# A two-layer MoE chain on one core: the order of VectorE's steps in a stage, and a wait of GpSimd

## The chip, the cores and the metric

The kernel runs on one core of a Trainium2 chip. The metric is the device time of one execution in microseconds, as the median of several runs. Five engines work at the same time, each through its own list of instructions in order: TensorE (PE, matrix products), VectorE (DVE), ScalarE (ACT, functions of one input), GpSimd (POOL) and SyncE (SP, which issues transfers). They meet through semaphores. SBUF is the memory that all engines share, PSUM holds the results of TensorE.

## The reference

```python
w = softmax(weight_gen)                       # over 7 taps, for each token and each of 8 heads
x = sum over taps of w * x shifted by 0..6    # 8192 tokens, 192 columns, "mixing"
gate = 1 / (1 + exp(-(x @ w_gate)))           # 192 -> 1536
x = (gate * (x @ w_val)) @ w_out              # layer 1, back to 192
h = x @ w_in                                  # layer 2, 192 -> 2048
P = a0 + a1*h + a2*h*h + a3*h*h*h
Q = 1 + |b0|*|h| + |b1|*h*h
out = (P / (Q + 1e-6)) @ w_out2               # 2048 -> 192
```

All values are float32. The big products run on values that are split into a high and a low part.

## The kernel before, in words

The 8192 tokens are cut into 17 chunks: 15 of 512 tokens and a first and a last one of 256. A chunk passes through mixing (GpSimd, 13 instructions: products with a tap, L900 and L904, and sums, L909), layer 1 in 12 column blocks `m` and layer 2 in 16 column blocks `n`, which go in pairs `p`. Work on different chunks is interleaved in *stages*: one turn of the loop over `k` does three blocks of layer 1 (`m = 3k` and the next two) and two pairs of layer 2 (`p = 2(k - OFF2)` and `p + 1`, OFF2 = 5), so that four stages make one chunk. Stages differ by k % 4 in what else they hold: the mixed block is turned into columns at 2 and its halves are subtracted at 3 (`x_turn`, `x_low`); the same is done with the result of layer 1 at 0 and 1 (`y_turn`, `y_low`); the softmax of a later chunk has steps in 1, 2 and 3. The last block that GpSimd mixes is done at k = 62, and the tail begins at k = 69 (`TAIL_AT`).

Each engine has its own loop over `k`, and the order inside a stage is written out by hand. In a stage:

- TensorE follows a list of units (`QUARTER`): three blocks of layer 1 and two pairs of layer 2, whose results alternate between two double banks of PSUM, and between them the second products of both layers (`out1`, `out2`; L536). A product may begin when the instruction that empties its bank is done (`wait_banks`): the first pair of layer 2 in a stage (L461, `ring<-yt,in_w`) takes the bank of block `m + 1`, which the gate of that block on VectorE empties; the second pair takes that of `m + 2`.
- ScalarE makes the sigmoid of each block of layer 1 (L741), and for each block of layer 2 the absolute value, the square (L754, L755) and the first linear term (L747); for a whole stage also a reciprocal square root and its square (L769, L776).
- GpSimd adds absolute value and square (`sum_of`, L1227), for the two pairs of the stage, and does up to four steps of mixing ahead of that; at k % 4 = 2 it is one step.
- VectorE multiplies sigmoid and value (`gated`, L1066, one input in PSUM), makes the numerators of four blocks (`numerators`, L1071 and L1075, one input in PSUM), and turns the reciprocal square root into the reciprocal of Q by a Newton step and multiplies: `newton_product` (L1089), `reciprocal` (L1096), `quotient` (L1105). These three read both inputs from SBUF, a whole pair at once (128 x 1024). The subtractions of `x_low` and `y_low` (L1026, L1049, L1052) and two steps of the softmax (L932, L944) also read two inputs from SBUF.

A quotient releases `out2` on TensorE (`s_g`), the `terms` on ScalarE that write over its buffers three pairs later, and in the kernel before also GpSimd: ahead of the mixing of a stage it waits until quotient `p - 3` is done, which is the second one that VectorE makes in that stage.

Of the kernel before, what the change touches and what calls it, by code (L numbers as in the profile page):

```python
# [39 lines left out]
OFF2 = 5  # L40
# [4 lines left out]
def moe_kernel(nc, x, weight_gen, w_gate, w_val, w_out1, w_in, w_out2, coef_a, coef_b, out):  # L45
# [22 lines left out]
    TURNED = range(EARLY + 1, NCH - 1)  # L68
    assert all(BLOCKS[c] == J for c in TURNED)

    def turned(c):

        return min(max(c - EARLY, 0), len(TURNED))
# [4 lines left out]
    def tokens(j):  # L78
        return BLOCKS[j] * P
# [4 lines left out]
    TAIL_AT = 4 * NCH + 1  # L84
# [32 lines left out]
    with ExitStack() as ctx:  # L117
# [3 lines left out]
        def sem(name):  # L121
            return ctx.enter_context(nc.semaphore(name))
# [5 lines left out]
        def bank(u, i, half=0):  # L128
            j = i // F1 if u == "1" else 2 * i // F2 if u == "2" else i
            return ring[place[u, i] % 2][:, half, 0:tokens(j)]  # L130
# [45 lines left out]
        def den(n, count=1):  # L176
            return slots(n % 8, count, n // F2)

        def sqr(n, count=1):
            return slots(8 + n % 8, count, n // F2)  # L180

        def num(n, count=1):
            return slots(16 + n % (2 * NPAIRS), count, n // F2)

        def u(m):
            return u1[m % NU][:, 0:tokens(m // F1)]
# [102 lines left out]
        s_g = sem("g_ready")  # L289
# [10 lines left out]
        def wait(eng, s, value):  # L300
            if value > 0:
                eng.wait_ge(s, value)
# [610 lines left out]
        def _(dve):  # L913
# [115 lines left out]
            def y_turn(j):  # L1029
                if j not in TURNED:  # L1030
                    return
                dve.wait_ge(s_out1, 2 * F1 * (j + 1))

                if j - 1 in TURNED:
                    dve.wait_ge(s_y_written, 64 * turned(j - 1))
                else:
                    dve.wait_ge(s_yT, j - turned(j - 1))
                for h in range(2):
                    nc.vector.transpose(y_stage.rearrange("p (b n r) -> p b n r", n=J, r=32)[:, :, 2 * h:2 * h + 2, :],
                                        acc1[:, h, 0:2 * D].rearrange("p (n b c) -> p b n c", n=2, c=32)  # L1040
                                        ).then_inc(s_y_turn, 1)

            def y_low(j):
                if not 0 <= j < NCH:
                    return
                dst, n = yt[j % 2], tokens(j)
                dve.wait_ge(s_yh, 2 * j + 1)
                if j in TURNED:
                    nc.vector.tensor_tensor(dst[1][:, :], dst[1][:, :].bitcast(F32), dst[0][:, :].bitcast(F32),  # L1049
                                            ALU.subtract).then_inc(s_y, 1)  # L1050
                    dve.wait_ge(s_yh, 2 * j + 2)
                    nc.vector.tensor_tensor(dst[3][:, :], dst[3][:, :].bitcast(F32), dst[2][:, :].bitcast(F32),  # L1052
                                            ALU.subtract).then_inc(s_y, 1)
                    return
                nc.vector.tensor_tensor(dst[1][:, 0:n], bank("Y", j, 0), dst[0][:, 0:n].bitcast(F32),
                                        ALU.subtract).then_inc(s_y, 1)
                dve.wait_ge(s_yh, 2 * j + 2)
                nc.vector.tensor_tensor(ys[1][:, 0:n // 2], bank("Y", j, 1)[:, 0:n // 2],
                                        ys[0][:, 0:n // 2].bitcast(F32), ALU.subtract).then_inc(s_y, 1)

            def gated(m):
                if not 0 <= m < N1:
                    return
                dve.wait_ge(s_val, m + 1)
                dve.wait_ge(s_sig, m + 1)
                nc.vector.tensor_tensor(u(m), bank("1", m, 1), u(m), ALU.mult).then_inc(s_u, 1)  # L1066
# [11 lines left out]
            def numerators(p):  # L1078
                if not 0 <= p < N2 // 2:
                    return  # L1080
                for n in (2 * p, 2 * p + 1):
                    quadratic(n)
                    cubic(n)

            def newton_product(p):
                if not 0 <= p < N2 // 2:
                    return
                dve.wait_ge(s_t, p // 2 + 1)
                nc.vector.scalar_tensor_tensor(out=den(2 * p, 2), in0=den(2 * p, 2), scalar=Q_CONST,  # L1089
                                               in1=sqr(2 * p, 2), op0=ALU.add, op1=ALU.mult).then_inc(s_e, 1)  # L1090

            def reciprocal(p):
                if not 0 <= p < N2 // 2:
                    return
                dve.wait_ge(s_e, p + 1)
                nc.vector.scalar_tensor_tensor(out=den(2 * p, 2), in0=den(2 * p, 2), scalar=2.0,  # L1096
                                               in1=sqr(2 * p, 2), op0=ALU.subtract, op1=ALU.mult,
                                               reverse0=True).then_inc(s_r[p % 2], 1)

            def quotient(p):  # L1100
                if not 0 <= p < N2 // 2:
                    return
                dve.wait_ge(s_r[p % 2], p // 2 + 1)
                dve.wait_ge(s_t3, 2 * p + 2)
                nc.vector.scalar_tensor_tensor(out=num(2 * p, 2), in0=num(2 * p, 2), scalar=coef[:, 0:1],  # L1105
                                               in1=den(2 * p, 2), op0=ALU.add, op1=ALU.mult).then_inc(s_g, 1)
# [18 lines left out]
            for k in range(OFF2):  # L1125
                m = 3 * k
# [39 lines left out]
            for k in range(OFF2, TAIL_AT):  # L1166
                m, p = 3 * k, 2 * (k - OFF2)
                gated(m)
                newton_product(p - 3)
                reciprocal(p - 3)  # L1170
                if k % 4 == 1 and k // 4 - 1 in TURNED:
                    y_low(k // 4 - 1)
                if k % 4 == 3 and k // 4 + 1 in TURNED:
                    x_low(k // 4 + 1)
                quotient(p - 3)
                gated(m + 1)
                if k % 4 == 0:
                    y_turn(k // 4 - 1)
                gated(m + 2)
                if k % 4 == 0 and k // 4 - 1 not in TURNED:  # L1180
                    y_low(k // 4 - 1)
                if k % 4 == 1:
                    for step in range(2, 6):
                        soft(k // 4 + 2, step)
                if k % 4 == 2:
                    x_turn(k // 4 + 1)
                    soft(k // 4 + 3, 0)
                if k % 4 == 3:
                    if k // 4 + 1 not in TURNED:
                        x_low(k // 4 + 1)  # L1190
                    soft(k // 4 + 3, 1)
                numerators(p)
                numerators(p + 1)
                newton_product(p - 2)
                reciprocal(p - 2)
                quotient(p - 2)
            for k in range(TAIL_AT, NK):
                p = 2 * (k - OFF2)
                if k == TAIL_AT:
# [12 lines left out]
        @block.gpsimd  # L1212
        def _(pool):
            pool.dma_start(coef[:, 0:4], coef_a.partition_broadcast(P)).then_inc(s_coef, 16)
            pool.dma_start(coef[:, 4:6], coef_b.partition_broadcast(P)).then_inc(s_coef, 16)
            nc.gpsimd.memset(qconst[:, :], Q_CONST)
            nc.gpsimd.memset(tiny[:, :], 1e-30)
            nc.gpsimd.memset(ident[:, :], 0.0).then_inc(s_ident, 1)
            pool.wait_ge(s_ident, 1)
            nc.gpsimd.affine_select(out=ident[:, :], in_=ident[:, :], compare_op=ALU.not_equal, fill=1.0,  # L1220
                                    base=0, pattern=[[-1, P]], channel_multiplier=1).then_inc(s_ident, 1)

            def sum_of(p):
                if not 0 <= p < N2 // 2:
                    return
                pool.wait_ge(s_abs, 2 * p + 2)
                nc.gpsimd.tensor_tensor(den(2 * p, 2), den(2 * p, 2), sqr(2 * p, 2), ALU.add).then_inc(s_q, 1)  # L1227

            for k in range(4 * EARLY - 5, TAIL_AT):
                c, part = divmod(k + 5, 4)  # L1230
                p = 2 * (k - OFF2)
                wait(pool, s_g, p - 2)
                for step in range(4):
                    if c < NCH and 4 * part + step < MIXES:
                        mix(pool, c, 4 * part + step)
                sum_of(p)
                sum_of(p + 1)
            for p in range(LATE_PAIR, N2 // 2):
                sum_of(p)
# [26 lines left out]
```

## Time and profile before

| what | us |
|---|---|
| median of 3 runs | 1498.42 (1498.38 to 1501.44) |
| the profiled execution, its own time | 1499.59 |
| its span on the engines | 1497.8 |
| PE busy (share of the span) | 1350.9 (90%) |
| DVE busy | 1124.6 (75%) |
| ACT busy | 1104.5 (74%) |
| POOL busy | 626.9 (42%) |
| mean granted clock of TensorE, of full speed | 0.962 |

Busy time is summed over the whole span, so it doesn't tell which engine the others wait for; that is read from the waits and from one stage on the timeline. Instructions of one engine overlap a little at their ends (VectorE: by some 0.08 us), so an instruction's end, and not its length, is what is compared with the next. An instruction that waits for something that no semaphore shows counts as busy and looks longer.

### The profile page before, as it was taken

To read this page: it belongs to the slowest core of one execution; us is meant where nothing else is said; L and a number is where in the kernel's file an instruction comes from. 1 tells how busy PE (TensorE), PEld (TensorE's weight loads), DVE (VectorE), ACT (ScalarE), POOL (GpSimd) and SP (SyncE) were. 2 spreads that over 40 slices of the span, in tenths; PEclk is the share of its full clock that TensorE was granted. 3 is DMA by queue.
4 is the path that set the end of the run, shared out by engine and by line. 5 is a ranking of instruction groups with operands and counts; after the bars stand their busy time and mean duration, and the time that the engine had idled before them with its cause. 6 is when DMAs were issued, how large, how long until landed. Compare 5 with 4: busy or idle time off the path is not lost.

```text
span 1497.8 us, 31609 instructions
## 1 busy us (share of the span) xinstructions
PE 1350.9 (90%) x13368; PEld 1189.4 (79%) x13368; DVE 1124.6 (75%) x1396; ACT 1104.5 (74%) x1445; POOL 626.9 (42%) x341
## 2 busy tenths in 40 slices
PE   6899899999999999999999999999999999988877
PEld 5688787887887878888888888888888888877765
DVE  7667778777778767777877877877776876676686
ACT  4378787877777876777867777787777786677765
POOL 0545453544544363463445445354454434222221
PEclk9999999999999999999999999999999999999989
DMA  8100202111021110102011021201101011000000
GB/s 222 38 31 16 61 15 66 26 36 37 19 66 26 52 40 11 56 26 66 26 52 40 1 66 26 66 26 41 33 16 63 26 47 36 1 12 25 12 8 17
DMA packets 46926, 58.00 MB, mean 39 GB/s; under 512 B 4928, under 2 KB 35010, under 8 KB 46784
## 3 DMA queue, kind: packets, MB, share of 16 engines
q1 hardware_dynamic: 46576, 55.75, 12.7%
q8 instruction: 105, 1.72, 0.5%
q14 instruction: 37, 0.30, 0.1%
q10 hardware_dynamic: 144, 0.23, 0.1%
q0 software_dynamic: 64, 0.00, 0.0%
HBM read 37.87 MB, written 16.52 MB: 36 GB/s over the span
## 4 chain that ended last, share of the span: by engine, by line
DVE 33%; ACT 26%; PE 23%; issue 17%; ACTq 0%; POOL 0%; POOLq 0%; DVEq 0%
DVE work L1089 10%; ACT work L747 9%; ACT work L755 8%; DVE work L1096 7%; PE acc L536 7%; ACT work L754 7%; PE ring L461 6%; DVE u L1066 5%; PE ring L466 5%; PE ring L478 4%; DVE work L1075 3%; DVE work L1071 3%; DVE work L1105 2%; DVE xt L1026 1%; ACT work L769 1%
## 5 line engine op out<-in xcount | busy, mean ns | idle before, releaser
L1227 POOL TENSOR_TENSOR work<-work 128x1024 f32<-128x1024 f32 (+1 forms) x136 | 306.8, 2256 | 329.5 <-ACT work L755 329.4
L536 PE MATMUL acc<-out_w,work 64*128 64x192 f32 x4096 | 409.1, 327 | 9.1 <-DVE work L1105 6.1
L1071 DVE TENSOR_TENSOR work<-ring,work 128x512 f32<-128x512 f32 (+1 forms) x272 | 179.5, 660 | 295.8 <-ACT work L747 295.8
L536 PEld LDWEIGHTS acc<-out_w,work 64*128 64x128 f32 x4096 | 354.5, 188 | 33.8 <-PE acc L536 8.6
L754 ACT ACTIVATE work<-ring,coef 128x512 f32<-128x512 f32 (+1 forms) x272 | 186.7, 686 | 245.3 <-PE ring L482 211.9
L536 PE MATMUL acc<-out_w,u 64*128 64x192 f32 x3072 | 317.8, 331 | 1.2
L909 POOL TENSOR_TENSOR mixed<-mixed,prod 128x768 f32<-128x768 f32 (+1 forms) x90 | 160.2, 1780 | 345.8 <-DVE work L1105 342.1
L536 PEld LDWEIGHTS acc<-out_w,u 64*128 64x128 f32 x3072 | 275.7, 194 | 22.2 <-PE acc L536 5.1
L461 PE MATMUL ring<-yt,in_w 64*128 64x512 f32 (+1 forms) x408 | 132.2, 434 | 101.8 <-DVE u L1066 93.7
L747 ACT ACTIVATE work<-ring,coef 128x512 f32<-128x512 f32 (+1 forms) x272 | 214.8, 790 | 0.0
L1075 DVE SCALAR_TENSOR_TENSOR work<-work,coef,ring 128x512 f32<-128x512 f32 (+1 forms) x272 | 194.9, 716 | 9.5
L461 PE MATMUL ring<-xt,gate_w 64*128 64x512 f32 (+1 forms) x612 | 185.1, 408 | 13.9 <-DVE u L1066 12.8
L478 PE MATMUL ring<-xt,val_w 64*128 64x512 f32 (+1 forms) x612 | 193.8, 423 | 1.5
L482 PE MATMUL ring<-xt,gate_w 64*128 64x512 f32 (+1 forms) x612 | 193.8, 423 | 0.0
L741 ACT ACTIVATE u<-ring 128x512 f32<-128x512 f32 (+1 forms) x204 | 116.5, 571 | 98.9 <-PE ring L482 98.1
L755 ACT ACTIVATE work<-ring,coef 128x512 f32<-128x512 f32 (+1 forms) x272 | 187.6, 690 | 0.0
L461 PEld LDWEIGHTS ring<-yt,in_w 64*128 64x128 f32 x408 | 76.2, 205 | 139.9 <-DVE u L1066 118.8
L463 PE MATMUL ring<-xt,val_w 64*128 64x512 f32 (+1 forms) x612 | 185.1, 408 | 0.0
L1089 DVE SCALAR_TENSOR_TENSOR work<-work 128x1024 f32<-128x1024 f32 (+1 forms) x136 | 173.1, 1276 | 2.1 <-ACT work L776 2.1
L1105 DVE SCALAR_TENSOR_TENSOR work<-work,coef 128x1024 f32<-128x1024 f32 (+1 forms) x136 | 166.9, 1228 | 3.5
L468 PE MATMUL ring<-xt,rest_w 64*128 64x512 f32 (+1 forms) x612 | 166.8, 378 | 0.0
L466 PE MATMUL ring<-xt,rest_w 64*128 64x512 f32 (+1 forms) x612 | 166.8, 378 | 0.0
(102 smaller groups left out, 2862.5 us busy)
## 6 DMA issues: line engine op xcount, KB each, us to landing
window<-in_x_dram SPq DMA_DIRECT2D x14, 960.0 KB, 5.3
out_dram<-zsb SPq DMA_DIRECT2D x15, 384.0 KB, 2.5
x_turned<-blocks SPq DMA_DIRECT2D x52, 96.0 KB, 2.0
y_turned<-y_stage SPq DMA_DIRECT2D x52, 96.0 KB, 1.9
xt<-x_turned SPq DMA_DIRECT2D x13, 256.0 KB, 2.9
xt<-x_turned SPq DMA_DIRECT2D x26, 128.0 KB, 3.0
yt<-y_turned SPq DMA_DIRECT2D x13, 256.0 KB, 2.9
yt<-y_turned SPq DMA_DIRECT2D x26, 128.0 KB, 3.0
```

Source lines behind the costliest of these rows:

```text
L461: nc.tensor.matmul(bank_top, w_top[h][TOP, c_top], xs[TOP, 0:n], start=at == 0, stop=False, skip_group_check=True)
L466: top = nc.tensor.matmul(bank_top, w_rest[h][TOP, c_rest], xs[TOP, 0:n], start=False, stop=False, skip_group_check=True)
L478: top = nc.tensor.matmul(bank_low, w_low[h][TOP, c_low], xs[TOP, 0:n], start=False, stop=at == 2, skip_group_check=True)
L536: last = nc.tensor.matmul(dst, src[rows, b * P:(b + 1) * P], w[rows, i, :], start=i == 0 and half == 0 and n == 0, stop=i == last_i and ha ...
L747: nc.scalar.activation(num(n), bank("2", p, half), ACT.Identity, scale=coef[:, 3:4], bias=coef[:, 2:3]).then_inc(s_t1, 1)
L754: nc.scalar.activation(den(n), bank("2", p, half), ACT.Abs, scale=coef[:, 6:7])
L755: nc.scalar.activation(sqr(n), bank("2", p, half), ACT.Square, scale=coef[:, 8:9]).then_inc(s_abs, 1)
L1071: nc.vector.tensor_tensor(num(n), bank("2", n // 2, n % 2), num(n), ALU.mult).then_inc(s_t2, 1)
L1075: nc.vector.scalar_tensor_tensor(out=num(n), in0=num(n), scalar=coef[:, 1:2], in1=bank("2", n // 2, n % 2), op0=ALU.add, op1=ALU.mult).the ...
L1089: nc.vector.scalar_tensor_tensor(out=den(2 * p, 2), in0=den(2 * p, 2), scalar=Q_CONST, in1=sqr(2 * p, 2), op0=ALU.add, op1=ALU.mult).then_ ...
L1105: nc.vector.scalar_tensor_tensor(out=num(2 * p, 2), in0=num(2 * p, 2), scalar=coef[:, 0:1], in1=den(2 * p, 2), op0=ALU.add, op1=ALU.mult). ...
L1227: nc.gpsimd.tensor_tensor(den(2 * p, 2), den(2 * p, 2), sqr(2 * p, 2), ALU.add).then_inc(s_q, 1)
```

## The change

VectorE's order inside a stage is rewritten. The quotient of the first pair, which stood at the end of a stage, is made in the next one, behind its first gate. The second gate stands behind the newton step of the other pair (behind `y_low` and ahead of that newton step at k % 4 = 1), the third gate behind the reciprocal; `y_turn` keeps its place behind the second gate; `x_low` goes behind the third gate. One quotient is left over at the start of the tail and is made there. On GpSimd the wait for the quotients ahead of the mixing is taken out.

```diff
             for k in range(OFF2, TAIL_AT):
                 m, p = 3 * k, 2 * (k - OFF2)
                 gated(m)
-                newton_product(p - 3)
+                quotient(p - 4)
+                if k % 4 == 1:
+                    if k // 4 - 1 in TURNED:
+                        y_low(k // 4 - 1)
+                    gated(m + 1)
+                    newton_product(p - 3)
+                else:
+                    newton_product(p - 3)
+                    gated(m + 1)
+                if k % 4 == 0:
+                    y_turn(k // 4 - 1)
                 reciprocal(p - 3)
-                if k % 4 == 1 and k // 4 - 1 in TURNED:
-                    y_low(k // 4 - 1)
+                gated(m + 2)
                 if k % 4 == 3 and k // 4 + 1 in TURNED:
                     x_low(k // 4 + 1)
                 quotient(p - 3)
-                gated(m + 1)
-                if k % 4 == 0:
-                    y_turn(k // 4 - 1)
-                gated(m + 2)
                 if k % 4 == 0 and k // 4 - 1 not in TURNED:
                     y_low(k // 4 - 1)
...
                 numerators(p + 1)
                 newton_product(p - 2)
                 reciprocal(p - 2)
-                quotient(p - 2)
+            quotient(2 * (TAIL_AT - OFF2) - 4)
             for k in range(TAIL_AT, NK):
...
             for k in range(4 * EARLY - 5, TAIL_AT):
                 c, part = divmod(k + 5, 4)
                 p = 2 * (k - OFF2)
-                wait(pool, s_g, p - 2)
                 for step in range(4):
```

## Rows read from the trace of the kernel before

**Rows 1.** The waits: engine, line, releaser: us in total, times, longest us.
```profile
POOL mixed L909 <- DVE work L1105: 342.1, 42, 9.1
PE ring L461 <- DVE u L1066: 106.5, 64, 2.7
```

**Rows 2.** Timeline of PE: start us, us, instruction, count, [idle before <-releaser].
```profile
727.41 0.49 PE L461 MATMUL ring<-yt,in_w 64*128 64x512 f32 x1 [1.15 <-DVE u L1066]
...
730.25 0.39 PE L461 MATMUL ring<-yt,in_w 64*128 64x512 f32 x1
...
749.43 0.79 PE L461 MATMUL ring<-yt,in_w 64*128 64x512 f32 x1 [2.24 <-DVE u L1066]
```

**Rows 3.** Timeline of DVE, the stage of kind 0 that begins at 718.49.
```profile
717.74 0.75 DVE L1075 SCALAR_TENSOR_TENSOR work<-work,coef,ring 128x512 f32<-128x512 f32 x1
718.40 1.46 DVE L1089 SCALAR_TENSOR_TENSOR work<-work 128x1024 f32<-128x1024 f32 x1
...
722.96 1.21 DVE L1089 SCALAR_TENSOR_TENSOR work<-work 128x1024 f32<-128x1024 f32 x1
...
726.67 0.68 DVE L1066 TENSOR_TENSOR u<-ring,u 128x512 f32<-128x512 f32 x1
...
728.23 0.65 DVE L1066 TENSOR_TENSOR u<-ring,u 128x512 f32<-128x512 f32 x1
732.45 0.69 DVE L1071 TENSOR_TENSOR work<-ring,work 128x512 f32<-128x512 f32 x1 [3.56 <-ACT work L747]
```

**Rows 4.** Timeline of DVE, the stage of kind 1 from 739.41 to 762.88.
```profile
738.66 0.75 DVE L1075 SCALAR_TENSOR_TENSOR work<-work,coef,ring 128x512 f32<-128x512 f32 x1
...
748.69 1.28 DVE L1066 TENSOR_TENSOR u<-ring,u 128x512 f32<-128x512 f32 x2
...
762.13 0.75 DVE L1075 SCALAR_TENSOR_TENSOR work<-work,coef,ring 128x512 f32<-128x512 f32 x1
```

**Rows 5.** Stretches: from:to us, PE, PEld, DVE, ACT, POOL busy, PEclk, DMA share, GB/s.
```profile
718.00:739.00 21.00, 19.85 (x206) 17.77 (x206) 16.10 (x20) 18.24 (x24) 11.56 (x7) 1.00 0.17 45
739.00:763.00 24.00, 21.76 (x210) 19.33 (x208) 19.21 (x25) 16.70 (x20) 12.08 (x7) 0.93 0.01 1
```

**Rows 6.** Timeline of ACT, the second sigmoid of the stage of kind 0.
```profile
724.16 0.60 ACT L741 ACTIVATE u<-ring 128x512 f32<-128x512 f32 x1
```

**Rows 7.** Timelines of POOL and DVE where a SBUF step meets GpSimd's work.
```profile
716.38 2.39 POOL L1227 TENSOR_TENSOR work<-work 128x1024 f32<-128x1024 f32 x1 [1.29 <-ACT work L755]
...
704.41 1.54 POOL L900 TENSOR_TENSOR mixed<-window,mixw 128x768 f32<-128x768 f32 x1 [9.13 <-DVE work L1105]
705.91 1.69 POOL L904 TENSOR_TENSOR prod<-window,mixw 128x768 f32<-128x768 f32 x1
...
705.45 0.75 DVE L932 TENSOR_TENSOR mixw<-mixw,top 128x224 f32<-128x224 f32 x1
```

**Rows 8.** Timelines of DVE and POOL in the tail: two newton steps with and without company.
```profile
1458.86 2.36 DVE L1089 SCALAR_TENSOR_TENSOR work<-work 128x512 f32<-128x512 f32 x2
...
1467.13 1.29 DVE L1089 SCALAR_TENSOR_TENSOR work<-work 128x512 f32<-128x512 f32 x2
...
1459.23 1.45 POOL L1227 TENSOR_TENSOR work<-work 128x512 f32<-128x512 f32 x1 [4.26 <-ACT work L755]
```

**Rows 9.** Timeline of POOL: a sum of the mixing, full and half size.
```profile
726.83 1.84 POOL L909 TENSOR_TENSOR mixed<-mixed,prod 128x768 f32<-128x768 f32 x1 [8.06 <-DVE work L1105]
...
1238.72 1.00 POOL L909 TENSOR_TENSOR mixed<-mixed,prod 128x384 f32<-128x384 f32 x1
```

**Rows 10.** Timelines of DVE and SP, and the page's DMA issues (median us to landing last).
```profile
773.09 0.98 DVE L1004 STREAM_TRANSPOSE blocks<-mixed 128x768 f32<-128x768 f32 x1 [0.75 <-POOL mixed L909]
...
778.94 0.59 SPq L352 DMA_DIRECT2D window<-in_x_dram  x1
...
window<-in_x_dram SPq DMA_DIRECT2D x14, 960.0 KB, 5.3
```

**Rows 11.** Timeline of PE behind the last mixing: the same product of layer 2.
```profile
1346.23 0.56 PE L461 MATMUL ring<-yt,in_w 64*128 64x512 f32 x1 [2.07 <-DVE u L1066]
```

## The prediction, made before the change was run

> **What bounds the kernel now.** I read the waits first, then one period of four stages on each engine's timeline, then the clock. A stage is one turn of the loop over `k`; its kind is k % 4, and I count time inside a stage from t = 0, the end of the last numerator (L1075) of the stage before.
>
> The waits name one place where TensorE loses time: the first product of layer 2 (call it 2A) waits for a gate, 106.5 us in 64 waits [rows 1]. Its bank is free only when `gated(m + 1)` has read it. The timeline of PE shows two sizes, 1.15 us in stages of kind 0 and 2 and 2.24 us in kinds 1 and 3 [rows 2]. In front of that gate VectorE is busy without a hole from t = 0: newton, reciprocal, quotient, gate, and the three again [rows 3]. The gate ends at 727.35 - 718.49 = 8.86 in kinds 0 and 2; in kinds 1 and 3, with two subtractions more, at 749.37 - 739.41 = 9.96 [rows 4]. From 2A the loop closes: TensorE, ScalarE's terms, numerators, t = 0. So a stage is chain plus a rest: 20.92 us = 8.86 + 12.06, and 762.88 - 739.41 = 23.47 us = 9.96 + 13.51 [rows 3, 4]. The rests differ by 1.45 us: after the wait of 2.24 us the matmul of 2A takes 0.79 us instead of 0.49 [rows 2], and the stage's mean clock is 0.93 instead of 1.00, part of it at the lower level of 1.2 GHz [rows 5]. A microsecond off this VectorE chain is a microsecond off the stage, until the wait is used up, and where a wait of 2.24 us goes, 1.45 us of clock comes back with it. The four kinds together take 2 x (20.92 + 23.47) = 88.8 us.
>
> **The order of VectorE's steps.** Ahead of `gated(m + 1)` the kernel now runs six SBUF steps (two each of newton, reciprocal, quotient); after the change newton, reciprocal, gate, quotient, newton: four. An SBUF step takes (726.67 - 722.96) / 3 = 1.24 us [rows 3], so by itself this takes 2.5 us off the chain, 3.7 us in kind 3, where the two subtractions also go behind the gate. `gated(m + 2)` keeps five steps ahead of it (six now); the product that reads its bank follows 2A by 730.25 - 727.41 = 2.84 us [rows 2], so that gate may end up to 2.8 us after the first. The quotient moved to the next stage costs nothing: TensorE reads it half a stage later, and VectorE has 3.56 us idle ahead of the numerators to end the longer chain in [rows 3]. `y_turn` keeps its place behind `gated(m + 1)` in kind 0, and its DMAs go as much later as that gate does; their reader is a stage away. ScalarE's second sigmoid ends at 724.76, t = 6.27 [rows 6], before any gate below.
>
> **GpSimd's wait.** It costs 342.1 us of GpSimd's time at L909 alone [rows 1], none of it on the path. What it did was keep the mixing out of VectorE's SBUF steps. In kinds 0, 1 and 3 a stage mixes four times, in kind 2 once; without the wait the first mix stands directly behind the sum of the stage before, which ends at 718.77, t = 0.28 [rows 7]: exactly where VectorE's chain begins.
>
> Do the two disturb each other? Three readings say yes. The newton behind the sum takes 1.46 us, not 1.21, and ends 1.09 us after the sum does [rows 3, 7]. A subtraction of 224 elements (L932) meets a mix that ends at 705.95 and ends at 706.20; the next mix, dispatched at 705.91, before the first was over, takes 1.69 us and not 1.54 as its like did, that is 1.40 from 706.20 [rows 7]. So a waiting VectorE step goes ahead of the next GpSimd instruction. In the tail two newtons that take 1.29 us together without company take 2.36 with a sum that is dispatched at 1459.23 while the first runs; the sum ends at 1460.68, the pair 0.54 after it [rows 8]. So a waiting GpSimd instruction goes ahead of the next VectorE step. They take turns, one whole instruction each. A gate beside a mix (728.23) takes 0.65 us, a numerator beside a sum (717.74) its 0.75 [rows 3, 7, 9]: only VectorE steps with both inputs in SBUF take part.
>
> The Trainium skill ("SBUF — State Buffer", section "SBUF: two separate sides") has this as an exclusive lock on a port pair for a whole instruction, and its rule for VectorE with two SBUF inputs speaks against this change. The page leaves open who is next when both queue. Were GpSimd to step back each time, the sum would be the first rival's; by the turns of [rows 8] it is the one below.
>
> **The walk.** Terms: a step behind a GpSimd instruction 1.09 us, otherwise 1.24; a subtraction of 512 columns 0.54; a gate 0.60 (1.28 us for two, 0.68 for one [rows 3, 4]); a product mix (L900, L904) 1.40 from the port's release, a sum mix (L909) 1.84 - 0.14 = 1.70 [rows 7 to 9].
>
> Kind 0 (sum, product, sum, product): newton ends 1.37; mix 3.07; reciprocal 4.16; mix 5.56 with the first gate beside it; quotient 6.65; mix 8.35; newton 9.44; `gated(m + 1)` 10.04. That is 1.18 later than 8.86. (The second gate: turn 0.9, reciprocal 12.1, gate 12.7, within the 2.84.) TensorE's wait grows to 2.33 us, over the size at which kinds 1 and 3 lose clock now: between +1.18 and +1.18 + 1.45.
>
> Kind 1, as kind 0 to 8.35; subtraction 8.89; mix 10.29; subtraction 10.83; gate 11.43 against 9.96: +1.47. The wait of 3.71 loses clock as now.
>
> Kind 2, one mix: newton 1.37; mix 3.07; reciprocal 4.16; gate 4.76; quotient 6.00; newton 7.24; gate 7.84 against 8.86: -1.02, of 1.15 that can be had.
>
> Kind 3: its first mix needs the new rows of x. They are fetched behind the turn of the mixed block (774.07), issued at 778.94 and there some 5.3 later, 10.17 after the turn [rows 10]. In kind 2 the turn would end at t = 11.9, so the rows come at 22.07, which is 2.17 of a kind 3 that begins 19.90 after kind 2. By then reciprocal holds the port to 2.61; mix 4.01; quotient 5.10; mix 6.50; newton 7.59; gate 8.19 against 9.96: -1.77. The wait falls from 2.24 to 0.47 and the clock's 1.45 comes back: -3.2.
>
> A period: 1.18 + 1.47 - 1.02 - 3.2 = -1.6 us, or -0.1 if kind 0 loses clock. I take the middle, -0.85, since 2.33 is hardly over 2.24. Twelve periods with full mixes (k = 11 to 58): -10 (-1 to -19).
>
> The last block's mixes are half as large (1.00 us for 1.84 [rows 9]); in k = 59 to 62 the same walk gives gates at 6.8, 7.7, 8.4, 7.0, so kinds 0 and 2 win their 1.15, kind 3 its 2.24 + 1.45, kind 1 1.56 + 1.45: -9. From k = 63 there is no mixing, and TensorE's wait of 2.07 there [rows 11] can be had: about -2 in five stages, -10 (-5 to -12). In the five stages before k = 11 the mixes are the same and VectorE's steps half as long; from nothing to kind 0's 1.18 in each, an estimate of +3 (0 to +6). Sum -26, from the profiled execution's 1499.59 us (span 1497.8) 1473.6. The median of the runs is 1.2 us lower: 1472, and as I rounded the gains up, **1473 us**; this case alone holds 1464 to 1487, short of its ends together (-40 and -9).
>
> **Rivals.**
> Turns aren't taken (chance 0.10): a VectorE step in the queue always beats GpSimd. Then the gate ends at 1.37 + 1.24 + 0.60 + 1.24 + 1.24 + 0.60 = 6.3 in every kind, all waits go, and a period loses 2 x (1.15 + 2.24 + 1.45) = 9.7: with thirteen periods, -10 for the end and +3, 1365 us. For it: L932 went ahead of a mix [rows 7]. Against: the two newtons [rows 8].
>
> The first mix slips in ahead of the newton (0.12): it stands ready behind its sum without a gap. Kind 0 then has its four mixes ahead of the gate, 11.44, and certainly loses clock; kind 1 has four already. A period is -0.1 + 1.40 = +1.3, +16 in twelve; with -9, -10 and +3 this is no change, 1498 us. Against: L932 again.
>
> The port decides against it (0.25; slower): the rows of x are there when kind 3 begins, so its four mixes meet the chain from the start, and each wait of 2 us costs clock. Newton 1.37, mix 2.77, reciprocal 3.86, mix 5.26, quotient 6.35, mix 8.05, newton 9.14, gate 9.74: -0.22, and a wait of 2.02 that keeps its clock loss. A period is +1.18 + 1.45 + 1.47 - 1.02 - 0.22 = +2.9, +35 in twelve, less 16: 1517 us. It turns on whether the rows land before the newton's end at 1.37 and whether 2.0 to 2.3 us of waiting still costs what 2.24 does. For it: kind 0's 2.33 is over that size. Against: the landing at 2.17, which needs a transfer 0.8 us faster.
>
> The forecast has 0.53. A measurement of this kernel tells about 0.2%, 3 us, from no change. Faster: nearly all of the forecast, the first rival, a part of the second: 0.63. Same: 0.12. Slower: the third, 0.25. The range takes in the forecast, the second rival and the nearer half of the third: 1440 to 1515.
>
> **What would show it.** After: newtons and quotients (L1089, L1105) lengthened to 2.5 to 3 us in kinds 0 and 1, with a mix between each two; mixes starting at the sum's end; 2A's wait near 2.3, 3.7, 0.1 and 0.5 us by kind; one or two half-clock stretches per four stages where there are two now; gates at 0.68 still. Wrong, if VectorE's steps keep 1.24 us beside the mixes (first rival), if the wait in kind 3 is near 2 us (third), or if kind 2 doesn't shorten to 19.9 us: then something other than this gate held TensorE.

## The result, and the profile after

The changed kernel takes 1479.51 us (median of 4 runs, 1478.90 to 1480.17) against 1498.88: a ratio of 0.9867, 95% interval 0.985 to 0.9885. The forecast was 1473 us. The profiled execution has a span of 1478.3 us.

The page's groups by line show what the engines paid (last columns: busy us, mean ns | idle us before), first before and then after:

```profile
L909 POOL TENSOR_TENSOR mixed<-mixed,prod 128x768 f32<-128x768 f32 (+1 forms) x90 | 160.2, 1780 | 345.8 <-DVE work L1105 342.1
L1089 DVE SCALAR_TENSOR_TENSOR work<-work 128x1024 f32<-128x1024 f32 (+1 forms) x136 | 173.1, 1276 | 2.1 <-ACT work L776 2.1
```

```profile
L909 POOL TENSOR_TENSOR mixed<-mixed,prod 128x768 f32<-128x768 f32 (+1 forms) x90 | 228.8, 2542 | 3.7
L1096 DVE SCALAR_TENSOR_TENSOR work<-work 128x1024 f32<-128x1024 f32 (+1 forms) x136 | 228.1, 1678 | 2.8
L1089 DVE SCALAR_TENSOR_TENSOR work<-work 128x1024 f32<-128x1024 f32 (+1 forms) x136 | 211.0, 1554 | 2.1 <-ACT work L776 2.1
```

The same work now takes longer on both engines, and GpSimd no longer idles ahead of the mixing's sums. (It still waits for ScalarE ahead of the sums of layer 2, L1232, the old L1227.)

VectorE's timeline in a stage of kind 0 (t = 0 at 809.10) answers to [rows 3]:

```profile
809.01 1.47 DVE L1089 SCALAR_TENSOR_TENSOR work<-work 128x1024 f32<-128x1024 f32 x1
810.51 2.74 DVE L1096 SCALAR_TENSOR_TENSOR work<-work 128x1024 f32<-128x1024 f32 x1
813.17 0.68 DVE L1066 TENSOR_TENSOR u<-ring,u 128x512 f32<-128x512 f32 x1
813.77 1.97 DVE L1105 SCALAR_TENSOR_TENSOR work<-work,coef 128x1024 f32<-128x1024 f32 x1
815.66 2.85 DVE L1089 SCALAR_TENSOR_TENSOR work<-work 128x1024 f32<-128x1024 f32 x1
818.43 0.68 DVE L1066 TENSOR_TENSOR u<-ring,u 128x512 f32<-128x512 f32 x1
```

GpSimd's timeline of the same stage:

```profile
807.00 2.39 POOL L1232 TENSOR_TENSOR work<-work 128x1024 f32<-128x1024 f32 x1 [1.29 <-ACT work L755]
809.35 2.81 POOL L909 TENSOR_TENSOR mixed<-mixed,prod 128x768 f32<-128x768 f32 x1
812.24 2.42 POOL L904 TENSOR_TENSOR prod<-window,mixw 128x768 f32<-128x768 f32 x1
814.73 2.69 POOL L909 TENSOR_TENSOR mixed<-mixed,prod 128x768 f32<-128x768 f32 x1
817.51 2.41 POOL L904 TENSOR_TENSOR prod<-window,mixw 128x768 f32<-128x768 f32 x1
```

The two lists are to be read as one. Sum to 809.39, newton to 810.48, mix to 812.16, reciprocal to 813.25, mix to 814.66, quotient to 815.74, mix to 817.42, newton to 818.51: every end on one engine stands about 1.09 us (VectorE), 1.41 us or 1.68 us (GpSimd) behind the end on the other. The first mix is dispatched at 809.35, before the sum has ended, and the waiting newton still goes first. The second gate ends at t = 10.01; the walk had 10.04. A gate is 0.68 us long as ever.

TensorE's waits at the first product of layer 2, in two stages of kind 0 and one of kind 1:

```profile
819.17 0.50 PE L461 MATMUL ring<-yt,in_w 64*128 64x512 f32 x1 [2.25 <-DVE u L1066]
842.64 0.79 PE L461 MATMUL ring<-yt,in_w 64*128 64x512 f32 x1 [3.67 <-DVE u L1066]
...
906.12 0.49 PE L461 MATMUL ring<-yt,in_w 64*128 64x512 f32 x1 [2.25 <-DVE u L1066]
```

Over the whole span L461's waits for a gate are 84.2 us in 52 waits, where [rows 1] has 106.5 in 64. Both figures also hold first products of layer 1 (`ring<-xt`, the same line); the first product of layer 2 alone has 75.5 us in 44 waits now and had 93.7 in 58. The stretches of the span, before and then after, cut at the ends of numerators (k = 11, 59, 63 and 69 begin there): length, busy time of PE, PEld, DVE, ACT and POOL, granted clock, then DMA's share and GB/s.

```profile
0.00:163.94 163.94, 144.34 (x1441) 119.53 (x1443) 113.86 (x179) 103.96 (x174) 64.91 (x48) 0.99 0.28 78
163.94:1227.54 1063.60, 981.49 (x9680) 875.07 (x9678) 813.39 (x971) 811.76 (x1011) 491.33 (x253) 0.96 0.13 39
1227.54:1316.30 88.76, 82.02 (x812) 73.02 (x810) 63.52 (x75) 63.91 (x80) 31.06 (x22) 0.96 0.06 16
1316.30:1438.64 122.34, 101.78 (x1047) 88.82 (x1043) 88.74 (x108) 91.59 (x120) 28.47 (x13) 0.93 0.06 17
```

```profile
0.00:164.85 164.85, 143.32 (x1441) 118.92 (x1443) 122.33 (x179) 104.26 (x175) 68.08 (x48) 1.00 0.28 78
164.85:1230.42 1065.57, 981.94 (x9680) 866.30 (x9678) 957.31 (x971) 811.93 (x1010) 607.86 (x253) 0.96 0.13 38
1230.42:1310.40 79.98, 79.05 (x812) 70.53 (x810) 68.58 (x76) 64.39 (x82) 40.40 (x22) 1.00 0.09 27
1310.40:1419.13 108.73, 97.44 (x1047) 84.86 (x1043) 87.65 (x109) 91.09 (x120) 28.45 (x13) 0.97 0.07 20
```

The 48 stages with full mixes, 71% of the span, gained nothing (+2.0 us). All of the gain is in the four stages whose mixes are half as large in the kernel itself (-8.8) and the six without any (-13.6); what follows is the same to 0.01 us.

### The profile page after: what moved, and what is told of

Same layout as the page of the kernel before. It is cut to its first block, busy times and chain, and to the rows that moved or that the text cites. A ratio compares the mean times of both kernels' runs of the same rounds, so it can differ in the third digit from the quotient of the medians.

```text
span 1478.3 us, 31560 instructions
## 1 busy us (share of the span) xinstructions
PE 1343.0 (91%) x13368; PEld 1173.5 (79%) x13368; DVE 1281.0 (87%) x1396; ACT 1104.9 (75%) x1445; POOL 755.9 (51%) x341
## 4 chain that ended last, share of the span: by engine, by line
PE 31%; DVE 29%; ACT 21%; issue 15%; DMA 3%; SPq 1%; ACTq 0%; POOL 0%; POOLq 0%; DVEq 0%
PE acc L536 12%; DVE work L1089 7%; PE ring L461 6%; ACT work L747 6%; DVE work L1105 6%; ACT work L755 5%; PE ring L478 5%; PE ring L466 5%; ACT work L754 5%; DVE u L1066 4%; DVE work L1075 3%; DVE work L1071 3%; DVE yt L1052 2%; ACT work L769 1%; DMA xt<-x_turned 1%
## 5 line engine op out<-in xcount | busy, mean ns | idle before, releaser
L1232 POOL TENSOR_TENSOR work<-work 128x1024 f32<-128x1024 f32 (+1 forms) x136 | 307.5, 2262 | 608.9 <-ACT work L755 608.9
L536 PEld LDWEIGHTS acc<-out_w,u 64*128 64x128 f32 x3072 | 272.6, 192 | 22.0 <-PE acc L536 5.1
L909 POOL TENSOR_TENSOR mixed<-mixed,prod 128x768 f32<-128x768 f32 (+1 forms) x90 | 228.8, 2542 | 3.7
L1096 DVE SCALAR_TENSOR_TENSOR work<-work 128x1024 f32<-128x1024 f32 (+1 forms) x136 | 228.1, 1678 | 2.8
L1089 DVE SCALAR_TENSOR_TENSOR work<-work 128x1024 f32<-128x1024 f32 (+1 forms) x136 | 211.0, 1554 | 2.1 <-ACT work L776 2.1
L461 PE MATMUL ring<-yt,in_w 64*128 64x512 f32 (+1 forms) x408 | 127.9, 422 | 84.2 <-DVE u L1066 75.5
L461 PE MATMUL ring<-xt,gate_w 64*128 64x512 f32 (+1 forms) x612 | 184.9, 408 | 19.5 <-DVE work L1075 9.6
L904 POOL TENSOR_TENSOR prod<-window,mixw 128x768 f32<-128x768 f32 (+1 forms) x90 | 191.9, 2132 | 5.9
L1105 DVE SCALAR_TENSOR_TENSOR work<-work,coef 128x1024 f32<-128x1024 f32 (+1 forms) x136 | 191.9, 1412 | 0.1
L461 PEld LDWEIGHTS ring<-yt,in_w 64*128 64x128 f32 x408 | 75.2, 202 | 121.6 <-DVE u L1066 99.5
```

Of the source, the lines that this page charges most:

```text
L461: nc.tensor.matmul(bank_top, w_top[h][TOP, c_top], xs[TOP, 0:n], start=at == 0, stop=False, skip_group_check=True)
L536: last = nc.tensor.matmul(dst, src[rows, b * P:(b + 1) * P], w[rows, i, :], start=i == 0 and half == 0 and n == 0, stop=i == last_i and ha ...
L909: nc.gpsimd.tensor_tensor(flat, flat, prod[:, 0:n, :].rearrange("p j d -> p (j d)"), ALU.add).then_inc(s_mix, 1)
```

## Experiments

The theory under test (A): VectorE's steps with two SBUF inputs and GpSimd's instructions take turns, so that the order of the gates won much and the removed wait gave it away. The rivals to it stand with each expectation. Mean length of a stage from k = 15 to 58, 11 of each kind, from the numerators' ends on VectorE's timeline, and the time at the lower level of the clock in these 44 stages:

| run | median us | ratio to before (95%) | kind 0 | 1 | 2 | 3 | sum | half clock, us |
|---|---|---|---|---|---|---|---|---|
| before | 1497.4 to 1498.9 | | 20.92 | 23.52 | 20.92 | 23.52 | 88.88 | 75.1 |
| the change | 1479.51 | 0.985 to 0.9885 | 22.32 | 25.26 | 19.73 | 21.32 | 88.64 | 64.8 |
| order alone | 1446.95 | 0.9647 to 0.9676 | 21.67 | 22.77 | 20.39 | 21.20 | 86.02 | 3.4 |
| wait removed alone | 1742.51 | 1.1618 to 1.1657 | 27.40 | 29.00 | 22.42 | 28.73 | 107.54 | 245.7 |
| change, softmax step earlier | 1479.37 | 0.9867 to 0.9899 | 22.95 | 25.27 | 19.74 | 20.39 | 88.35 | 71.7 |
| change, mixing behind the gate | 1444.39 | 0.963 to 0.9661 | 20.25 | 23.01 | 19.42 | 22.79 | 85.47 | 20.5 |
| change, half-size mixes | 1416.92 | 0.9391 to 0.9495 | 20.32 | 20.71 | 20.43 | 21.76 | 83.22 | 13.7 |
| half-size, behind the gate | 1390.59 | 0.9273 to 0.9301 | 19.57 | 20.16 | 20.40 | 21.48 | 81.61 | 0.0 |
| behind the gate, softmax step | 1421.87 | 0.9476 to 0.9515 | 19.43 | 23.03 | 19.43 | 21.41 | 83.29 | 0.0 |
| all three | 1388.70 | 0.9256 to 0.9288 | 20.19 | 20.16 | 20.40 | 20.55 | 81.30 | 0.0 |

### The order alone

```diff
 # GpSimd, on the changed kernel
+                wait(pool, s_g, p - 2)
                 for step in range(4):
```

> The changed kernel with GpSimd's wait for the quotients put back: VectorE's new order alone. Theory A (VectorE's steps with two SBUF inputs and GpSimd's instructions take turns, one whole instruction each, so the change gave away with the wait most of what the order won): the chain to the second gate is newton 1.4, reciprocal, gate, quotient, newton, gate, some 6.3 us without mixes in it, TensorE's waits at the first product of layer 2 mostly go, and with them the half-clock stretches. The mixing comes later, the last sum of a stage with it, which costs the newton behind it 1 to 2 us; about 6 us less per four stages than the kernel before, 1400 us (1380 to 1430). Rival B (what paid is the wait's removal, GpSimd being done sooner, and the order of gates is worth little): near the kernel before, 1490 to 1500. Rival C (what is left is TensorE's own work and its clock): near the changed kernel, 1470 to 1485.

1446.95 us: 32 us faster than the change. B and C fall: the removed wait cost more than it brought. But the size is 47 us off A's 1400, and outside A's range. VectorE and GpSimd where a stage of kind 0 begins (t = 0 at 789.44):

```profile
789.36 2.88 DVE L1089 SCALAR_TENSOR_TENSOR work<-work 128x1024 f32<-128x1024 f32 x1
792.27 3.29 DVE L1096 SCALAR_TENSOR_TENSOR work<-work 128x1024 f32<-128x1024 f32 x1
795.48 0.68 DVE L1066 TENSOR_TENSOR u<-ring,u 128x512 f32<-128x512 f32 x1
```

```profile
788.78 5.69 POOL L1232 TENSOR_TENSOR work<-work 128x1024 f32<-128x1024 f32 x2
```

The late mixing pushes both sums of the stage behind the numerators. The newton waits for the first and the reciprocal for the second, so that even the first gate ends at t = 6.7 and TensorE waits 1.7 us for it. I had counted the newton's wait alone. The collision has moved from the mixes to the sums.

### The wait removed alone

```diff
 # GpSimd, on the kernel before
-                wait(pool, s_g, p - 2)
```

> The kernel before with GpSimd's wait taken out and nothing else. Theory A: the old chain has six SBUF steps ahead of the second gate, so all four mixes stand in it: newton 1.4, mix 3.1, reciprocal 4.2, mix 5.6, quotient 6.7, mix and first gate 8.4, newton 9.4, mix 10.8, reciprocal 11.9, quotient 13.2, gate 13.8 instead of 8.86; +5 us in three kinds of stage, +1.5 in kind 2, and kinds 0 and 2 lose clock too: 17 to 19 us per four stages, about 1700 us (1640 to 1740). Rival B: faster than the kernel before, 1480. Rival C: no change, 1495 to 1500, since the port's turns are hidden in VectorE's idle time.

1742.51 us, a sixth slower than before, and with it B and C are out. In kind 0 (t = 0 at 953.52) the chain is newton, mix, reciprocal, and so on, as walked:

```profile
953.43 1.45 DVE L1089 SCALAR_TENSOR_TENSOR work<-work 128x1024 f32<-128x1024 f32 x1
954.92 2.73 DVE L1096 SCALAR_TENSOR_TENSOR work<-work 128x1024 f32<-128x1024 f32 x1
957.69 2.45 DVE L1105 SCALAR_TENSOR_TENSOR work<-work,coef 128x1024 f32<-128x1024 f32 x1
960.06 0.68 DVE L1066 TENSOR_TENSOR u<-ring,u 128x512 f32<-128x512 f32 x1
960.66 2.24 DVE L1089 SCALAR_TENSOR_TENSOR work<-work 128x1024 f32<-128x1024 f32 x1
962.93 2.45 DVE L1096 SCALAR_TENSOR_TENSOR work<-work 128x1024 f32<-128x1024 f32 x1
965.42 1.28 DVE L1105 SCALAR_TENSOR_TENSOR work<-work,coef 128x1024 f32<-128x1024 f32 x1
966.62 0.68 DVE L1066 TENSOR_TENSOR u<-ring,u 128x512 f32<-128x512 f32 x1
```

The second gate ends at t = 13.78, expected 13.8; in kind 1 at 14.90. In kinds 0, 1 and 3 TensorE waits at two places of a stage, for the first gate too, and loses clock at both. Four stages take 18.7 us more than before, as expected (17 to 19). The time is 42 us over the expected 1700 and just over the range's end, 1740, since the stages outside these 44 lose another 37 us: 9.6 up to k = 10, 20.5 in the first period (k = 11 to 14) and 7.1 from k = 59 on.

### The softmax's subtraction, earlier

In four of eleven stages of kind 3 the change lasts 22.8 to 23.2 us and not 20.3 to 20.8. VectorE, GpSimd and TensorE of the changed kernel there:

```profile
714.95 2.54 DVE L932 TENSOR_TENSOR mixw<-mixw,top 128x224 f32<-128x224 f32 x1
717.41 0.68 DVE L1071 TENSOR_TENSOR work<-ring,work 128x512 f32<-128x512 f32 x1
```

```profile
714.45 2.79 POOL L1232 TENSOR_TENSOR work<-work 128x1024 f32<-128x1024 f32 x1 [1.17 <-ACT work L755]
```

```profile
720.32 0.49 PE L461 MATMUL ring<-xt,gate_w 64*128 64x512 f32 x1 [2.47 <-DVE work L1075]
```

A step of 0.38 us stands behind a sum that ends at 717.24; the numerators begin at 717.41, and TensorE waits 2.47 us for them.

```diff
                 if k % 4 == 2:
                     x_turn(k // 4 + 1)
                     soft(k // 4 + 3, 0)
+                    soft(k // 4 + 3, 1)
                 if k % 4 == 3:
...
-                    soft(k // 4 + 3, 1)
```

> The changed kernel with the softmax's subtraction (L932) made in kind 2, right behind the maximum, and not in kind 3 behind the quotient. In the changed kernel four of eleven stages of kind 3 last 22.8 to 23.2 us and not 20.3: there L932 stands ahead of the numerators, meets the first sum of GpSimd, waits for all of it, and TensorE then waits 2.1 to 2.5 us for the numerators. Theory A: those waits go, all stages of kind 3 are near 20.3, less what the next stage gave back (0.8 each): -7 to -9 us, 1471 us (1468 to 1475). Rival (the long stages come from the late landing of x's new rows or of the turned block): no change, 1478 to 1481.

1479.37 us: no change. Theory A's time is wrong, its place right; the rival's time came, but not for its reason alone. Kind 3 falls from 21.32 to 20.39 us, none over 20.8; kind 0 rises from 22.32 to 22.95. Behind a long kind 3 the next stage had met fewer mixes (they had begun earlier in it) and lasted 21.2 us; now it has its whole chain, waits 2.2 us, and more often loses clock: at half clock 71.7 us and not 64.8. Most of what the edit won was given back one stage on.

The rival's late landing is the other half of the cause, as the trace shows. In the change, the four long stages of kind 3 are those where the new rows of x land latest, at t = 3.23 to 4.76 (1.83 to 3.00 in the other seven): only there does L932 begin after the sum and wait for it. With the step moved, four stages again have landings at 3.25 to 3.67, and none of them is long.

### The mixing behind the second gate

```diff
 # GpSimd, on the changed kernel
+                if k >= OFF2:
+                    pool.wait_ge(s_u, min(3 * k + 2, N1))
                 for step in range(4):
```

> The changed kernel, with GpSimd's mixing of a stage waiting for that stage's second gate (m + 1), not for a quotient. Theory A: the chain to that gate holds no mix, 6.3 to 6.9 us, and the mixes meet only the reciprocal, the third gate and the quotient behind it, which have some 3 us to spare; sums end on time. No wait of TensorE at the first product of layer 2 in kinds 0, 2 and 3 and under 1 us in kind 1, stages of 19.8 us: 1375 us (1360 to 1400), faster than the order alone. Rival B: slower than the changed kernel, since mixing starts later. Rival C: no gain over it, 1470 to 1485.

1444.39 us, the same as the order alone within their intervals and not faster, as A had it, and 69 us off my 1375. Kind 2 came out as expected (19.42), kind 0 nearly (20.25). Kinds 1 and 3 did not: the mixes now meet what stands behind the gate there, the subtractions, the quotient and the softmax. VectorE ahead of the numerators of a stage of kind 3:

```profile
867.91 2.03 DVE L1026 TENSOR_TENSOR xt<-xt,xt 128x512 fp32r<-128x512 f32 x1
869.87 2.85 DVE L1105 SCALAR_TENSOR_TENSOR work<-work,coef 128x1024 f32<-128x1024 f32 x1
872.64 1.73 DVE L932 TENSOR_TENSOR mixw<-mixw,top 128x224 f32<-128x224 f32 x1
874.29 0.68 DVE L1071 TENSOR_TENSOR work<-ring,work 128x512 f32<-128x512 f32 x1
```

TensorE then waits for the numerators instead of the gate (54.6 us in 31 waits; the gates 32.1).

### Half-size mixes

```diff
-    MIXES = 2 * K - 1
+    MIXES = 2 * (2 * K - 1)
 # mix(): each of the 13 instructions becomes two, on half the chunk's blocks;
 # a half waits for its own half of the instruction before
+            k, half = divmod(step, 2)
...
-                for step in range(4):
+                for step in range(8):
```

> The changed kernel with each of GpSimd's mixing instructions cut into two of half its blocks (26 instead of 13 for a chunk; the same elements, one call more each, about 1.00 us and 0.86 us instead of 1.84 and 1.54). Theory A (turns of one whole instruction): a VectorE step that meets the mixing waits for half as much. Kind 0: newton 1.4, half mix 2.2, reciprocal 3.3, half mix 4.0, quotient 5.1, half mix 6.0, newton 7.1, second gate 7.7 instead of 10.0; kind 1 8.4 instead of 11.4; the stages come near those of the last block, which is mixed in such sizes already: 19.7, 20.5, 19.7, 20.0 us, some 80 us in four stages instead of 88, about 1385 us (1370 to 1420). Rival (the two engines share the port's bandwidth while both run, so that the same elements cost the same delay): no change from the changed kernel or a little slower for the extra calls, 1478 to 1495.

1416.92 us. The same elements, cut smaller, cost VectorE less, so the two engines don't share a rate: a turn is an instruction. A stage of kind 0 (t = 0 at 773.39), line numbers four higher:

```profile
773.31 1.88 DVE L1093 SCALAR_TENSOR_TENSOR work<-work 128x1024 f32<-128x1024 f32 x1
775.22 1.91 DVE L1100 SCALAR_TENSOR_TENSOR work<-work 128x1024 f32<-128x1024 f32 x1
...
778.86 1.88 DVE L1093 SCALAR_TENSOR_TENSOR work<-work 128x1024 f32<-128x1024 f32 x1
780.67 0.68 DVE L1070 TENSOR_TENSOR u<-ring,u 128x512 f32<-128x512 f32 x1
```

The second gates end at t = 7.96 and, in kind 1, 8.44; expected 7.7 and 8.4. The median is 32 us over 1385 (the four runs go from 1404 to 1420). Kinds 0, 2 and 3 are 0.6, 0.7 and 1.8 us longer than expected: kind 2 has 20.43 us with no wait of TensorE in it, and five of eleven stages of kind 3 take 23 us and more, where the numerators are late as above.

### Combinations

Half-size mixes behind the second gate:

```diff
 # GpSimd, on the kernel with half-size mixes
+                if k >= OFF2:
+                    pool.wait_ge(s_u, min(3 * k + 2, N1))
                 for step in range(8):
```

> Both together: the mixing in half sizes, and begun behind the second gate. Theory A: kinds 0 and 2 stay at the 19.4 us that they have behind the gate; in kinds 1 and 3 the newton, the quotient, the two subtractions and the softmax wait for half as much, so the third gate and the numerators come 1 to 2 us sooner: some 81 to 82 us in four stages instead of 84.7, 1405 us (1390 to 1430). Rival (shared bandwidth): as with whole mixes behind the gate, 1440 to 1450.

1390.59 us, at the lower end of A's range, and no stretch at half clock is left in the 44 stages. Kind 2 has 20.40 us, not the expected 19.4, again without a wait of TensorE. Whole mixes behind the gate with the softmax's subtraction in kind 2:

```diff
 # on the kernel with the mixing behind the gate
                 if k % 4 == 2:
+                    soft(k // 4 + 3, 1)
                 if k % 4 == 3:
-                    soft(k // 4 + 3, 1)
```

> Whole mixes begun behind the second gate, and the softmax's subtraction made in kind 2. With mixes behind the gate alone, stages of kind 3 last 22 to 24 us, and TensorE waits 2.2 to 2.6 us there for numerators that stand behind L932 in its turns. Theory A: without L932 the numerators begin some 1.6 us sooner and nothing gives it back, since kind 0 has no wait left that could grow into a loss of clock: 1428 us (1418 to 1438). Rival (as in the changed kernel, where the same edit gained nothing: it is given back in the next stage): 1440 to 1448.

1421.87 us: the edit that gained nothing on the change gains 22 us here. Kind 3 falls by 1.4 us and nothing is given back, as expected; kind 0, behind it, falls by 0.8 too. All three edits together:

```diff
 # on the kernel with half-size mixes behind the gate
                 if k % 4 == 2:
+                    soft(k // 4 + 3, 1)
                 if k % 4 == 3:
-                    soft(k // 4 + 3, 1)
```

> Half-size mixes, begun behind the second gate, and the softmax's subtraction in kind 2. Theory A: what is left in kind 3 of the half-size run is a wait of 0.55 us for the numerators in each of its stages and one of up to 1.5 us for a late gate, which begins with the turned block's transfer and not with the port; only the first goes: -6 us, 1384 us (1378 to 1392). Rival (the late transfer alone sets kind 3): no change, 1388 to 1394.

1388.70 us, a time that lies in A's range and in the rival's: kind 3 wins 0.9 us, which the rival excludes, and kind 0 loses 0.6. With half-size mixes the softmax step is worth nothing that can be told from the time. This version beats both kernels, 7.3% under the kernel before. What holds it at 81.3 us for four stages is TensorE. Its waits and its busy time in the 44 stages:

```profile
PE ring L461 <- DVE u L1070: 16.5, 19, 1.6
245.70:1140.00 894.30, 876.19 (x8892) 765.02 (x8890) 817.07 (x890) 743.85 (x923) 580.04 (x375) 1.00 0.14 42
```

That is 79.7 us of work and 1.5 of these waits in four stages, so four stages at 19.4 us, which kind 2 had behind the gate (77.7), are not within reach while TensorE has the same work. The kernel before has 6.7 us of waits (74.1 in the 44 stages) and 75.1 us at half clock, half of which, 3.4 us in four stages, is lost: its 88.9 us are 78.7 us of work and these two.

## Why the prediction was right, and where its sum was off

**The mechanism** was right as forecast: strict turns of whole instructions, the waiting engine next. Second gates by the walk and as measured in the change's 44 stages: kind 0 10.04 and 10.02 (seven stages; 9.1 to 9.3 in the four behind a long kind 3); kind 1 11.43 and 11.43; kind 2 7.84 and 7.67; kind 3 8.19 and 7.92 to 8.71, 8.31 on average. TensorE's waits 2.33, 3.71, 0.13, 0.47 came as 2.2 in those seven stages, 3.6 to 3.7, none, and up to 0.98. The first rival (VectorE always first) and the second (a mix slips in ahead of the newton) are refuted by the two lists of the result. For the third, the rows of x land at t = 2.26 in the stage below, forecast 2.17, and between 1.83 and 4.76 in the eleven stages of kind 3, never by the 1.37 that the rival needs. So kind 3 starts its mixes late, as in the forecast, and often later:

```profile
878.02 1.80 POOL L900 TENSOR_TENSOR mixed<-window,mixw 128x768 f32<-128x768 f32 x1 [1.96 <-DMA window<-in_x_dram]
```

**The sum**, term by term:

| stretch | forecast, us | measured | 
|---|---|---|
| up to k = 10 | +3 (0 to +6) | +0.9 |
| k = 11 to 58, full mixes | -10 (-1 to -19) | +2.0 |
| k = 59 to 62, half-size mixes | -9 | -8.8 |
| k = 63 to 68, none | -10 (-5 to -12) | -13.6 |
| all | -26 | -19.5 |

The term that was mis-sized is the steady one, by 12 us. In the eleven periods from k = 15 on the sum is 0.6 us too favourable each: kind 3 by 1.0 and kind 1 by 0.3, while kinds 0 and 2 came 0.5 and 0.2 better. The first period adds 5 us. That the total is only 6.5 us off is in part luck: the first and the last term erred the other way, by 2 and 4 us. The parts, from the trace:

- Kind 3 was forecast to gain 3.2 us and gains 2.2 on average: seven stages gain some 3.1, four only 0.3 to 0.7. The walk took one landing of x's rows, and ended at the gate. I didn't carry it on to the last step ahead of the numerators, the softmax's L932, which meets the first sum where the rows land late. The experiment that moves it shows the place; and that the next stage takes the gain back, which no walk of a single stage shows.
- Kind 1 loses 1.74 us, not 1.47: in three of the eleven stages the part at half clock behind its wait is twice as long as in the other eight, and the stage lasts 25.96 us instead of 24.9 to 25.1.
- The first of the twelve periods loses 4.6 us: its kind 0 (186.70 to 213.45) lasts 26.75 us at a mean clock of 0.87, 4.6 us more than before. TensorE waits there for two gates, 2.35 and 1.20 us (1.24 and 0.30 before), and 6.83 us are at half clock (none before). No run tests it.

Kind 0 was between its bounds: +1.40 on average. The doubt about its clock was right both ways. The two waits of 2.25 us among TensorE's waits in the section on the result are equal; after the first the stretch is at full clock, after the second at 0.93:

```profile
809.00:831.00 22.00, 19.75 (x206) 17.38 (x204) 19.54 (x20) 18.48 (x24) 15.00 (x7) 1.00 0.16 43
...
896.00:919.00 23.00, 20.75 (x198) 18.34 (x198) 18.94 (x20) 17.93 (x23) 14.38 (x7) 0.93 0.16 42
```

The first stage lasts 22.05 us, the second 23.67. Of seven stages of kind 0 with this wait four lost clock.

The six last stages gained more than bounded; four of them (k = 64 to 67) hold the gain. There TensorE waited at two gates, and I had counted one: 2.07 us [rows 11], and another of up to 2.6 us for the first gate, which the new order also brings sooner (1.3 us at most now). [rows 1] lumps the two, since both products are on L461. Three of these stages also had 3.41 us at half clock each, and have none now.

Two smaller slips: the order alone takes 3.6 us off the chain in kind 3 by the prediction's own terms, not 3.7; and in kind 1 three SBUF steps stand ahead of the second gate, not four, as its walk has it.

## What to carry to other kernels

Before a wait between two engines is taken out as idle time of the one that waits, look whether it keeps their SBUF work apart: read the two timelines as one list and see whether an end on the one follows an end on the other by a fixed time. Where they must meet, what counts is the length of one instruction and what stands behind the meeting: the new order with the other engine's instructions cut in half, and started behind the step that someone waits for, was worth 7% here, where the order alone gave 3.4% and order and removal together 1.3%. And walk a changed stage on to the start of the next one: a gain can be gone one stage later.

## What the runs showed of the hardware that I had not expected

Equal waits of TensorE (2.25 us) cost clock in one stage and not in another, so a price per wait is an average: four of seven stages here, seven of eleven with the softmax step moved (waits of 2.2 to 2.3 us). What decides it stays open. A GpSimd instruction that is dispatched before its predecessor's end still lets a waiting VectorE step in between (809.35, above): in all 29 places of the 44 stages where a mix is dispatched so behind a sum, the waiting step ends 1.08 to 1.09 us after the sum. The prediction had only VectorE's steps with both inputs in SBUF take turns, which is too narrow: L938, a step of the softmax with one SBUF input of 128 x 32, takes 0.18 us in the change, with no mix beside it, and 1.40 us behind a mix where the mixing starts behind the gate.
